# Rounding the later weight sets of a two-layer expert kernel on VectorE instead of ScalarE

## The diff under test

The roundings of the later sets leave ScalarE's program and stand in VectorE's, ahead of the subtractions: per half set two roundings (`tensor_copy`), then two subtractions. The initial increment of the semaphore `s_round` moves along. Besides, five reads of a register from a table are written with `value_load` and bounds instead of `load` and `snap`.

```diff
@@ sync (and the same for sets)
-                        eng.load(until_reg[g % 2], until[0:1, g:g + 1])
-                        split = eng.snap(until_reg[g % 2])
+                        split = eng.value_load(until[0:1, g:g + 1], min_val=0, max_val=2 * E)
@@ scalar
-            def round_pieces(g, pieces):
-                for i in pieces:
-                    eng.wait_ge(s_raw[i], g * 16)
-                    eng.sem_inc(s_act, 1)
-                    eng.activation(wts[:, bass.ds(g % 2, 1), 0, i * PIECE:(i + 1) * PIECE],
-                                   raw[:, i, :].unsqueeze(1), ACT.Copy).then_inc(s_round, 1)
...
-            def split(n, turns):
-
-                if may_turn(n - 1):
-                    with eng.If(turns[n - 1] != 0):
-                        round_pieces(turns[n - 1], W2H)
-                if may_turn(n):
-                    L, t = place_of(n)
-                    eng.wait_ge(s_plan, L + 1)
-                    eng.load(turn_reg[n % 2], turn[L][0:1, t:t + 1])
-                    turns[n] = eng.snap(turn_reg[n % 2])
-                    with eng.If(turns[n] != 0):
-                        round_pieces(turns[n], W1H)
...
-            eng.sem_inc(s_round, PPS)
...
-                split(n, turns)
@@ vector
             def low_pieces(g, pieces):
+                for i in pieces:
+                    eng.wait_ge(s_raw[i], g * 16)
+                    eng.sem_inc(s_dve, 1)
+                    eng.tensor_copy(wts[:, bass.ds(g % 2, 1), 0, i * PIECE:(i + 1) * PIECE],
+                                    raw[:, i, :].unsqueeze(1)).then_inc(s_round, 1)
                 for i in pieces:
                     eng.wait_ge(s_round, g * PPS + (i + 1))
...
-                    eng.load(turn_reg[n % 2], turn[L][0:1, t:t + 1])
-                    turns[n] = eng.snap(turn_reg[n % 2])
+                    turns[n] = eng.value_load(turn[L][0:1, t:t + 1], min_val=0, max_val=2 * E)
...
             low_set(PPS - 1)
+            eng.wait_ge(s_low[PPS - 1], 1)
+            eng.sem_inc(s_round, PPS)
@@ tensor
-                    eng.load(need_reg[n % 2], need[L][0:1, t:t + 1])
-                    need_of[n] = eng.snap(need_reg[n % 2])
+                    need_of[n] = eng.value_load(need[L][0:1, t:t + 1], min_val=0, max_val=2 * E)
```

More of the change, by code:

```diff
@@ L425, in _ @@
             e = eng.snap(first_reg)
-            eng.load(sets_reg, sets[0:1, 0:1])
-            split = eng.snap(sets_reg)
+            split = eng.value_load(sets[0:1, 0:1], min_val=0, max_val=E)
             for i in range(PPS):
@@ L718, in _ @@
         def _(eng):
-            turn_reg = [ctx.enter_context(eng.register(f"turn_act{r}")) for r in range(2)]
             used_reg = [ctx.enter_context(eng.register(f"used_act{r}")) for r in range(3)]
             more_reg = ctx.enter_context(eng.register("more_act"))
-            W1H, W2H = range(PPS // 2), range(PPS // 2, PPS)
-            def round_pieces(g, pieces):
-                for i in pieces:
-                    eng.wait_ge(s_raw[i], g * 16)
-                    eng.sem_inc(s_act, 1)
-                    eng.activation(wts[:, bass.ds(g % 2, 1), 0, i * PIECE:(i + 1) * PIECE],
-                                   raw[:, i, :].unsqueeze(1), ACT.Copy).then_inc(s_round, 1)
             def router_loads(n):
@@ L878, in route_exp2 @@
                 eng.activation(eo[:, :], osel[:, :], ACT.Exp, scale=-1.0).then_inc(s_ex2, 1)
-            eng.sem_inc(s_round, PPS)
             round_x(0)
             route_exp(B - 1)
-            turns, use = {}, {}
+            use = {}
             for n in range(2 * TILES + 3):
@@ L935, in _ @@
                         eng.sem_inc(s_hh, 2)
-                split(n, turns)
         @block.vector
         def _(eng):
-            turn_reg = [ctx.enter_context(eng.register(f"turn_dve{r}")) for r in range(2)]
             used_reg = [ctx.enter_context(eng.register(f"used_dve{r}")) for r in range(3)]
```

## The computation

```python
attn_out = _attn_ref(q, k, v, w_phi)                      # 8 x 8 x 576 x 64
x = attn_out.transpose(0, 2, 1, 3).reshape(4608, 512)

# an expert layer (both layers; the second has no modality bias, and a sigmoid gate more)
logits = x @ w_gate + modality_bias[modality_id]
e_idx = np.argmax(logits, axis=1)
gate_w = softmax(logits)[np.arange(N), e_idx]
for e in range(E):
    mask = e_idx == e
    h = np.maximum(x[mask] @ w1[e], 0.0)
    out[mask] = gate_w[mask, None] * (h @ w2[e])
```

## Where the time went without the edit

| | |
|---|---|
| time, median of three runs | 1454.42 us (1454.2 to 1460.55) |
| the profiled execution's span | 1451.3 us |
| PE (TensorE matmul) busy | 1413.2 us, 97% |
| DVE (VectorE) busy | 773.6 us, 53% |
| ACT (ScalarE) busy | 588.8 us, 41% |
| POOL (GpSimd) busy | 525.0 us, 36% |

### Its profile

The page is one execution under the profiler, slowest core; times in us unless marked ns, Lnnn a source line. Parts: engine busy times, 40 slices in busy tenths (PEclk is TensorE's granted clock), DMA queues, the critical chain, the costliest instruction groups (busy, mean ns, idle before and its releaser), DMA issues. The chain is left out here.

```text
span 1451.3 us, 35060 instructions
## 1 busy us (share of the span) xinstructions
PE 1413.2 (97%) x10894; PEld 1221.0 (84%) x10894; DVE 773.6 (53%) x1412; ACT 588.8 (41%) x1026; POOL 525.0 (36%) x573
## 2 busy tenths in 40 slices
PE   7999999999899999999999999789999999999997
PEld 6999999999788888888888888678888888888886
DVE  4888888898965233244533234656223454344352
ACT  5788887888423221232421222413112233223231
POOL 3445554555641332332432333443223233232222
PEclk9999999999999999999999999889999999999999
DMA  5544444458344111223322112443211442242211
GB/s 131 120 110 107 100 111 111 106 120 227 106 168 152 45 37 38 45 89 88 111 87 38 45 38 65 126 146 115 90 45 35 161 160 95 100 156 102 95 37 42
DMA packets 180854, 141.65 MB, mean 98 GB/s; under 512 B 131131, under 2 KB 149947, under 8 KB 180160
## 3 DMA queue, kind: packets, MB, share of 16 engines
q1 hardware_dynamic: 156976, 92.43, 22.0%
q0 software_dynamic: 19936, 46.42, 10.8%
q10 hardware_dynamic: 3760, 0.33, 0.2%
HBM read 105.92 MB, written 32.67 MB: 95 GB/s over the span
## 5 line engine op out<-in xcount | busy, mean ns | idle before, releaser
L1748 PE MATMUL bank<-wts,hh 128*128 (+1 forms) x1280 | 327.3, 398 | 1.1 <-ACT hh L872 0.9
L1748 PEld LDWEIGHTS bank<-wts,hh 128*128 128x128 f32 x1280 | 235.7, 189 | 47.7 <-issue 1.6
L872 ACT ACTIVATE hh<-bank 128x512 fp32r<-128x512 f32 x160 | 87.0, 595 | 445.4 <-PE bank L1778 445.4
L1731 PE MATMUL bank<-wts,xh 128*128 (+1 forms) x640 | 257.6, 402 | 9.7 <-issue 5.4
L1733 PE MATMUL bank<-wts,xl 128*128 (+1 forms) x640 | 251.3, 393 | 0.0
L1732 PE MATMUL bank<-wts,xh 128*128 (+1 forms) x640 | 250.6, 392 | 0.0
L1364 DVE TENSOR_SCALAR ys<-bank,pair 128x512 f32<-128x512 f32 x80 | 60.0, 750 | 284.6 <-PE bank L1748 284.6
L1748 PE MATMUL bank<-wts,hl 128*128 (+1 forms) x640 | 172.6, 392 | 0.0
L655 POOL DMA_INDIRECT x_tokens<-ys,pair x43 | 43.8, 1019 | 326.1 <-DVE ys L1364 312.2
L1354 DVE TENSOR_SCALAR hid<-bank 128x512 f32<-128x512 f32 x80 | 55.1, 689 | 193.9 <-PE bank L1733 193.3
L655 POOL DMA_INDIRECT out<-ys,pair x40 | 40.7, 1016 | 312.0 <-DVE ys L1364 292.0
(11 more groups left out here) (289 smaller groups left out, 2366.5 us busy)
## 6 DMA issues: line engine op xcount, KB each, us to landing
raw<-in_moe_w SPq DMA_DIRECT2D x52, 1024.0 KB, 6.4
ks<-in_k SPq DMA_DIRECT2D x64, 128.0 KB, 3.0
qs<-in_q SPq DMA_DIRECT2D x64, 128.0 KB, 3.6
vs<-in_v SPq DMA_DIRECT2D x64, 128.0 KB
x_tokens<-xo SPq DMA_DIRECT2D x32, 256.0 KB, 4.2
wts<-raw POOLq DMA_DIRECT2D x4, 1024.0 KB, 7.9
xin<-x_tokens,pair POOLq DMA_INDIRECT x86, 4.4
bins<-pair,idx POOLq DMA_INDIRECT x83, 3.9
```

What stands on the lines that cost most here:

```text
L872: eng.activation(hh[:, half * 4:half * 4 + 4, :].rearrange("p a n -> p (a n)"), src[:, :], ACT.Copy).then_inc(s_hh, 1)
L1731: eng.matmul(dst[:, :], xh[:, c, :], wh, start=c == 0, stop=False)
L1748: last = eng.matmul(b_y[:, :], h_[:, c, :], wts[:, bass.ds(p_, 1), s_, at:at + D], start=c + m + s_ == 0, stop=c + m == FC)
```

## Forecast, written ahead of the run

TensorE was taken to bound the expert stage; 89.3 us off ScalarE and VectorE's 33.8 us of waiting gave next to nothing, the added roundings just fitted, perhaps 1 us less: 1453.5 us, range 1447 to 1461.

## Timing with the edit

About level: a run takes 0.48% more time than it did.

The kernel after takes 1461.07 us, median of 14 runs, against 1454.63 us: a ratio of 1.0048, interval 1.0037 to 1.0059. It is slower by about half a per cent, 6.4 us by the medians and some 7 us by the ratio, and stands just above the upper bound of the range, 1461 us, where no change had been forecast.

A forecast was written before the change was run, and what follows sets the result against it.

The forecast's parts named there:

- TensorE bounds the expert stage, and the other engines matter only where they make it wait: Expert stage: matmuls follow almost without a gap; TensorE's waits for VectorE or ScalarE results are a few microseconds.
- The added work just fits into a tile: In the tile shown, two roundings at the bound end the weights about 2.9 us later, clipping by 1178.0, transposes from 1178.02.
- The sum is about zero: Whole kernel: work taken and added lies off TensorE's path; perhaps 1 us less from TensorE's waits.
- The way to the other side: Tiles with routing steps: copy at the bound, clipping and low inputs late, 0.65 us per half set, 1470 us; slower 0.14.
- the bound that this rival needed: VectorE's rounding: at most 2.29 us, the time of a subtraction of the same shape; own estimate about 1.1 us.

## Afterwards

### Why the prediction was wrong

The change makes the kernel about half a per cent slower (1461.07 against 1454.63 us, a ratio of 1.0048), and the loss arises around the change from the first expert layer to the second. About 4 us of it are VectorE's: there two sets of weights meet, the added roundings do not fit into VectorE's idle time, a result of VectorE comes 4.0 us later, and TensorE's next matmuls with it. Of the 24 half sets (half an expert's weights each, two roundings) four stand at the end of the first layer: with only these four rounded on VectorE the kernel took 1461.43 us, and with only these four given back to ScalarE 1456.94 us, both with the new register reads. About 3 us are the register reads with bounds that came along: with them alone the kernel took 1457.39 and 1456.19 us (1.0022 and 1.0019 of the kernel before).

- **TensorE bounds the expert stage, and the other engines matter only where they make it wait.** Right. The tiles fell behind only around places where TensorE's waits grew, though by more than the waits alone.
- **The added work just fits into a tile.** Right for the tile that was looked at, a tile of the second layer with half a set. A rounding takes 1.24 us there, and VectorE has the hidden layer's clipped half 1.9 us before TensorE comes to it. Twenty of the 24 half sets on VectorE cost nothing that the runs show: with them there and the other four on ScalarE, the kernel was no slower than with the bounded reads alone.
- **The sum is about zero.** This is the step that failed: that one tile stood for all. At the end of the first layer two sets follow in consecutive tiles, and one tile's round holds two half sets. In the kernel before VectorE's four subtractions filled it from 911.83 to 920.65, and the clipping ended about half a microsecond ahead of the transposes at 921.77. With the roundings the clipping began at 925.71, and TensorE waited 1.1 us for it. One tile earlier the routing steps came late behind a half set: TensorE waited 0.4 us for them, and then stood 1.3 us more before the next tile's first product, where it stands 0.3 us with the bounded reads alone. From a fixed point of VectorE's program two tiles earlier to the end of that clipping it takes 28.3 us before and with the reads alone, and 32.35 us both with all roundings on VectorE and with only these four half sets there. The sum had this term at nothing; it measures 4.0 us. Six roundings, 6.9 us from start to start, came into this stretch, and only 2.9 us of VectorE's idle time could go in exchange.
- **Why 1.5 us of direct waits cost 4 us.** The prediction asked whether VectorE is ready when TensorE's matmuls come. But TensorE's sequencer waits for the clipped half too, and behind it must read registers and branch over an unused tile (the program has 43 tiles for each layer, of which 40 are filled) before the next matmul can go out. From the end of this clipping to that matmul it takes 3.02 to 3.04 us in all kernels with the bounded reads and no others added, and 2.86 us in the kernel before. So VectorE's whole delay of 4.0 us reaches TensorE there. In the kernel after 1.5 us of it show as waits for VectorE and 2.0 us as longer waits for the sequencer, which went from 0.3 and 1.3 us with the reads alone to 1.3 and 2.3 us. With only the four half sets on VectorE there was no wait for the clipping at all, and the same loss. What the granted clock adds or gives back behind this point was not separated: from 920 to 1000 us its mean was 0.89 of 2.4 GHz before, with the reads alone and with only the four half sets on VectorE, and 0.85 after, a mix of that level and 1.2 GHz.
- **The bounded reads got no term at all.** They were seen in the diff and left unpriced. In TensorE's program one takes 0.65 us from its start to the next read's, against 0.45 us for the plain one. Over the ordinary tiles this is hidden (the distance between the tiles of the kernels before and after stays at 0.75 us from tile 3 to tile 35). At the change of layers it is not: with the reads alone the tiles fall behind by 1.3 and 1.5 us there, in two traces; the rest of their 3 us was not located. That reads in unused tiles lie on TensorE's path was shown with two idle ones added to each: the kernel took 1463.02 us, 6.8 us more.
- **The way to the other side** named late results in tiles with routing steps, at 16 us over 24 half sets. The kind was near, but only four half sets mattered, and the copy ran at little more than half the bound that this rival needed. No row gives its 0.65 us for each half set.

### What to carry to other kernels

Test a claim that added work fits on the fullest stretch of the engine, not on a typical one: look for the place where two pieces of periodic work meet, and where the bounding engine has the least lead. Price each part of a diff, also one that only rewrites a register read: on a path of branches over unused work a few tenths of a microsecond per read stand on the critical chain. Ask also when the bounding engine's sequencer gets the result, and what it has still to do before the next matmul; a wait that the matmuls don't show can delay them all the same. A stop of TensorE can cost more than its length, since the granted clock of what follows may be lower: where two idle reads in each unused tile lengthened a wait from 1.0 to 1.9 us, the eight matmuls behind it took 3.65 instead of 2.11 us, at a granted clock of 0.52 instead of 1.00. It need not be so: behind stops of 1.3 us in front of the same product the granted clock was 0.57 in one trace and 1.00 in another.

### What the runs showed of the hardware

VectorE's roundings held up GpSimd. Its issue of the small gathers took 0.98 us in the mean before and 1.25 us after (busy time of all 80: 78.4 to 99.7 us); an issue that met two roundings (1176.72 to 1179.08) took 2.42 us and ended 0.1 us behind them:

```profile
1176.78 2.42 POOL L629 DMA_INDIRECT pair<-bins,rowi  x1 [0.30 <-issue]
```

With the bounded reads alone and all roundings on ScalarE it stood at 0.98 us again, and also with 8 of the 48 roundings on VectorE; with 40 of them it stood at 1.23 us. The Trainium skill, "SBUF — State Buffer" (section "Who interferes with whom"), states that a copy or cast of VectorE in a two-port mode contends with GpSimd, and that whichever issues first blocks the other for the whole instruction; the trace agrees with this row. It cost no time that these runs show: with 40 roundings on VectorE the kernel took 1456.94 us, with the reads alone 1457.39 us.
